# Splitting and placing the first pair of heads by other engines and two queues, and loading the overflow tile count earlier

### What is the reference?

```
# attention over 2 x 8 heads, 768 positions, 64 dimensions, with 6 hash bits
q_bits = (einsum('bhsd,dk->bhsk', q, proj) > 0)        # k_bits likewise
mask   = q_bucket[:, :, :, None] == k_bucket[:, :, None, :]
scores = where(mask, (q @ k.T) / sqrt(64), -1e9)
attn   = softmax(scores) @ v                            # to (1536, 512)
# dense layer
h = x @ w_in; g = h * clip(h + 3, 0, 6) / 6; x = g @ w_out
# second layer: 8 experts, each token goes to its two best
logits = x @ w_gate + log1p(exp(x @ w_noise)) * noise
out[token] += weight * (relu(x[token] @ w1[e]) @ w2[e])  # for both experts
```

### What does the change do?

For the first pair alone, ScalarE makes the high parts (with the scale of q inside the instruction), VectorE the low parts; TensorE hashes q and k in turn into two banks. VectorE zeroes one pair of pad tiles ahead of this and multiplies the bits of k; GpSimd zeroes the other six. SyncE's queue places q and its bits, ScalarE's queue k and its bits. The first scores wait for the first head's eight copies, the second head's are counted apart. The loads of v and of the second pair stand behind the placements. Every engine loads the tile count into its register beside the routing (SyncE behind its first load of rows, GpSimd behind its scatters, the others before the first expert), and the branch at the end uses that register. The diff, cut to its core (each remaining engine gets its `extra = overflow_tiles(...)` in the same manner, and a wait on all of `aug_ready` becomes `placed(...)`):

```diff
@@ -210,6 +210,8 @@
         v_high = sem("v_high")
         v_split = sem("v_split")
         pads_zeroed = sem("pads_zeroed")
+        own_pads = sem("own_pads")
+        first_placed = sem("first_placed")
         small_loaded = sem("small_loaded")
         aug_ready = [sem(f"aug_ready{r}") for r in range(2)]
         k_bits_ready = sem("k_bits_ready")
@@ -335,6 +337,10 @@
 
             return 2 * each * m + (each * (r + 1) + plus)
 
+        def placed(r, times):
+
+            return aug_ready[r], 16 * QK_DMAS * times - (16 * QK_DMAS // 2 if r == 0 else 0)
+
         def run_of(m, g):
 
             return BODY // RUN * m + g // RUN, g // RUN % 2, g % RUN
@@ -403,10 +409,13 @@
                 return lastT_h[:, f, :], lastT_l[:, f, :]
             return hT_h[:, n % 2, :], hT_l[:, n % 2, :]
 
-        def over_overflow(eng, tile):
+        def overflow_tiles(eng):
 
             eng.wait_ge(tables_ready, 1)
-            extra = eng.value_load(tiles_i[0:1, 0:1], min_val=0, max_val=OVT)
+            return eng.value_load(tiles_i[0:1, 0:1], min_val=0, max_val=OVT)
+
+        def over_overflow(eng, extra, tile):
+
             with eng.If(extra > 0):
                 with eng.Fori(0, OVT) as j:
                     with eng.If(extra > j):
@@ -431,6 +440,14 @@
                 for h in range(2):
                     sp.dma_start(tiles[n][h][D:KMASK, :].bitcast(FP32),
                                  rows[row + h * 32:row + h * 32 + 2 * NBITS, :]).then_inc(aug_ready[n], 16)
+
+            def first_q(h):
+                placed_h = (first_placed, aug_ready[0])[h]
+                for tiles, row, part in ((q_hl, 0, q_pair_h), (q_hm, 0, q_pair_h), (q_hl, D, q_pair_l)):
+                    if part is q_pair_l:
+                        sp.wait_ge(q_split, 1)
+                    sp.dma_start(tiles[0][h][row:row + D, :].bitcast(FP32),
+                                 part[h * D:(h + 1) * D, :].bitcast(FP32)).then_inc(placed_h, 16)
 
             def place_q(n, pair):
                 sp.wait_ge(q_split, pair + 1)
@@ -480,13 +497,17 @@
 
             sp.dma_start(proj_f, proj).then_inc(proj_loaded, 16)
             load_all(0)
+            sp.wait_ge(q_high, 1)
+            first_q(0)
+            first_q(1)
+            sp.wait_ge(bits_ready, 2)
+            sp.wait_ge(pads_zeroed, 2)
+            for h in range(2):
+                sp.dma_start(q_hm[0][h][D:KMASK, :].bitcast(FP32), bits[h * 32:h * 32 + 2 * NBITS, :]) \
+                    .then_inc((first_placed, aug_ready[0])[h], 16)
             load(v_raw, v_in, 0, v_loaded)
-            sp.wait_ge(pads_zeroed, 1)
-            place_q(0, 0)
-            place_k(0, 0)
+            sp.wait_ge(k_split, 1)
             load_all(1)
-            place_q_bits(0, 0)
-            place_k_bits(0, 0)
             sp.wait_ge(const_ready, 1)
 
             def body(m):
@@ -575,6 +596,7 @@
                 load_piece(k)
             sp.wait_ge(low_scattered, 16 * NT)
             load_rows(0)
+            extra = overflow_tiles(sp)
             sp.wait_ge(high_scattered, 16 * NT)
             for e in range(NE - 1):
                 if e >= 1:
@@ -622,22 +644,21 @@
             nc.gpsimd.iota(token_i, pattern=[[S, B], [1, SC]], base=0, channel_multiplier=SC)
             nc.gpsimd.iota(step_i, pattern=[[P, NT]], base=CAP, channel_multiplier=0).then_inc(ident_ready, 1)
 
-            pool.wait_ge(ident_ready, 4)
-            for r in range(2):
+            for tiles in (k_lm[0], q_hm[1], k_lm[1]):
+                pool.wait_ge(ident_ready, 4)
                 for h in range(2):
-                    nc.gpsimd.memset(q_hm[r][h][D:P, :].bitcast(FP32), 0.0)
-                    last = nc.gpsimd.memset(k_lm[r][h][D:P, :].bitcast(FP32), 0.0)
-            last.then_inc(pads_zeroed, 1)
-            pool.wait_ge(pads_zeroed, 1)
+                    last = nc.gpsimd.memset(tiles[h][D:P, :].bitcast(FP32), 0.0)
+                last.then_inc(own_pads if tiles is q_hm[1] else pads_zeroed, 1)
 
             def scale_q(pair):
                 pool.wait_ge(q_loaded, 16 * pair + 16)
                 nc.gpsimd.tensor_scalar(q_raw, q_raw, -SCALE, 0.0, ALU.mult, ALU.add).then_inc(q_scaled, 1)
 
             def high_q(pair):
-                pool.wait_ge(q_scaled, pair + 1)
-                if pair >= 1:
-                    pool.wait_ge(aug_ready[(pair - 1) % 2], 16 * QK_DMAS * ((pair + 1) // 2))
+                pool.wait_ge(q_scaled, pair)
+                pool.wait_ge(*placed((pair - 1) % 2, (pair + 1) // 2))
+                if pair == 1:
+                    pool.wait_ge(first_placed, 16 * QK_DMAS // 2)
                 nc.gpsimd.tensor_scalar(q_pair_h, q_raw, 1.0, 0.0, ALU.mult, ALU.add).then_inc(q_high, 1)
 
             def low_q(pair):
@@ -706,12 +727,8 @@
                 nc.gpsimd.tensor_tensor(x0T_l[:, at], o_sum, x0T_h[:, at].bitcast(FP32), ALU.subtract) \
                     .then_inc(x0_low, 1)
 
-            scale_q(0)
-            high_q(0)
-            low_q(0)
-            high_k(0)
-            low_k(0)
-            spread_bits(0)
+            pool.wait_ge(own_pads, 1)
+            pool.wait_ge(pads_zeroed, 3)
             for h in range(2):
                 split_v(h, 0)
 
@@ -816,6 +834,24 @@
             for i in range(2):
                 nc.scalar.activation(proj_h[:, i, :], proj_f[:, i, :], ACT.Copy, scale=(-1.0, 1.0)[i]) \
                     .then_inc(proj_high, 1)
+
+            act.wait_ge(q_loaded, 16)
+            nc.scalar.activation(q_pair_h, q_raw, ACT.Copy, scale=-SCALE).then_inc(q_high, 1)
+            act.wait_ge(k_loaded, 16)
+            nc.scalar.copy(k_pair_h, k_raw).then_inc(k_high, 1)
+            act.wait_ge(k_high, 1)
+            for h in range(2):
+                for tiles, row, part in ((k_hh, 0, k_pair_h), (k_hh, D, k_pair_h), (k_lm, 0, k_pair_l)):
+                    if part is k_pair_l:
+                        act.wait_ge(k_split, 1)
+                    act.dma_start(tiles[0][h][row:row + D, :].bitcast(FP32),
+                                  part[h * D:(h + 1) * D, :].bitcast(FP32)) \
+                        .then_inc((first_placed, aug_ready[0])[h], 16)
+            act.wait_ge(pads_zeroed, 2)
+            act.wait_ge(k_bits_ready, 1)
+            for h in range(2):
+                act.dma_start(k_lm[0][h][D:KMASK, :].bitcast(FP32), bits[KROW + h * 32:KROW + h * 32 + 2 * NBITS, :]) \
+                    .then_inc((first_placed, aug_ready[0])[h], 16)
 
             def load_small():
                 act.dma_start(wg_sb, w_gates).then_inc(small_loaded, 16)
@@ -1017,6 +1054,17 @@
                 for n, (lhsT, rhs) in enumerate(pairs):
                     ins = mm(o, lhsT, rhs, start=first and n == 0, stop=last and n == len(pairs) - 1)
                 return ins
+
+            def first_hashes():
+                for i, (high, low, split) in enumerate(((q_pair_h, q_pair_l, q_split), (k_pair_h, k_pair_l, k_split))):
+                    pe.wait_ge(split, 1)
+                    for half, bank in enumerate((MISC, PVB)):
+                        cols = slice(half * HALF, (half + 1) * HALF)
+                        ins = products(banks[:, bank, 0:HALF],
+                                       [(proj_h[:, i, :], high[:, cols]), (proj_h[:, i, :], low[:, cols]),
+                                        (proj_l[:, i, :], high[:, cols])], i == 0, i == 1)
+                        if i == 1:
+                            ins.then_inc(hash_ready, 1)
 
             def hashes(half, drained=None, normed=None):
 
@@ -1078,6 +1126,8 @@
 
                 run, _, _ = run_of(m, g)
                 pe.wait_ge(diag_ready, 2 * run + 2)
+                if is_first(m) and g < RUN:
+                    pe.wait_ge(const_ready, 1)
                 if not (is_first(m) and g < RUN):
                     pe.wait_ge(o_normed, run)
                 products(banks[:, bank, 0:HALF], [(ones_r, d.rearrange("p u q -> p (u q)")) for d in (diag_h, diag_l)]) \
@@ -1085,11 +1135,8 @@
 
             pe.wait_ge(ident_ready, 2)
             pe.wait_ge(proj_ready, 2)
-            pe.wait_ge(q_split, 1)
-            pe.wait_ge(k_split, 1)
-            hashes(0)
-            hashes(1, 1)
-            pe.wait_ge(aug_ready[0], 16 * QK_DMAS)
+            first_hashes()
+            pe.wait_ge(first_placed, 16 * QK_DMAS // 2)
             scores(0, 0, 0, 0, True)
 
             def body(m):
@@ -1102,7 +1149,9 @@
                             r2, c2 = ((g + 1) // STEPS) % 2, (g + 1) % STEPS
                             if c2 == 0:
 
-                                pe.wait_ge(aug_ready[r2], 16 * QK_DMAS * (m + (1 if r2 == 1 else 2)))
+                                pe.wait_ge(*placed(r2, m + (1 if r2 == 1 else 2)))
+                            if is_first(m) and g + 1 == RUN:
+                                pe.wait_ge(*placed(0, 1))
                             scores(n + 1, (g + 1) % 2, r2, c2, is_first(m) and g == 0)
                         half = hash_in(m, r, c)
```

(56 more changed lines are left out.)

### What does the profiler show before the change?

How to read it: one execution, slowest core, us unless ns; L and a number is a source line. 1 busy time by engine, 2 the same in 40 slices (tenths; PEclk the granted TensorE clock), 3 DMA queues, 4 the chain that set the end, 5 groups by cost and what they waited for, 6 DMA issues and landing times.

```text
span 907.4 us, 13778 instructions
## 1 busy us (share of the span) xinstructions
PE 826.9 (91%) x4600; PEld 762.7 (84%) x4600; DVE 519.6 (57%) x1015; ACT 431.7 (48%) x822; POOL 293.8 (32%) x377
## 2 busy tenths in 40 slices
PE   2799999999989999999999980399999999999994
PEld 1699999999978888888888860399999999999982
DVE  1599999999955546444644544145464554645520
ACT  0488888888855446444544430134333333433310
POOL 6587788878430000000000004601322413224131
PEclk9999999999999999999999995599999999999997
DMA  5767797777345334222223204644654746546120
GB/s 156 182 193 212 195 271 206 213 210 172 115 133 208 98 108 173 86 92 92 95 92 93 81 25 164 220 153 127 211 165 147 211 137 208 169 135 197 27 77 27
DMA packets 60105, 133.35 MB, mean 147 GB/s; under 512 B 9464, under 2 KB 12792, under 8 KB 60048
## 3 DMA queue, kind: packets, MB, share of 16 engines
q1 hardware_dynamic: 52080, 114.20, 42.8%
q0 software_dynamic: 7680, 18.18, 6.0%
q10 hardware_dynamic: 288, 0.25, 0.1%
HBM read 80.87 MB, written 27.40 MB: 119 GB/s over the span
## 4 chain that ended last, share of the span: by engine, by line
PE 88%; DMA 2%; DVE 2%; POOL 2%; SPq 2%; issue 2%; ACT 0%; POOLq 0%; DVEq 0%
PE banks L1018 78%; PE banks L1055 7%; PE banks L1260 1%; PE banks L1247 1%; SPq L427 1%; DMA xs<-x_sorted 1%; POOL x_sorted L764 1%; DMA wo_raw<-in_moe_w_out_dram 1%; DMA o_main<-o_odd 0%; PE banks L1174 0%; DMA k_lm<-bits 0%; DMA x_sorted<-x_all,sl_lo 0%; POOL k_lm L629 0%; POOL q_hm L628 0%; SPq L432 0%
## 5 line engine op out<-in xcount | busy, mean ns | idle before, releaser
L1018 PE MATMUL banks<-xT_h,experts 128*128 128x400 f32 x512 | 144.9, 348 | 1.2 <-DVE xT_l L1364 1.2
L1018 PE MATMUL banks<-hT_h,experts 128*128 128x400 f32 x448 | 120.1, 349 | 0.0
L781 POOL DMA_INDIRECT out_dram<-y_sb,put_at x32 | 41.3, 1290 | 200.8 <-DVE y_sb L1678 148.9
L1403 DVE TENSOR_SCALAR_CACHE_REDUCE probs<-banks 128x768 f32<-128x768 f32 x96 | 91.9, 958 | 23.9 <-PE banks L1018 20.6
L764 POOL DMA_INDIRECT x_sorted<-x_all,sl_lo x12 | 12.0, 1002 | 288.3 <-DVE sl_hi L1613 284.9
L831 ACT ACTIVATE probs<-probs,neg_max 128x768 f32<-128x768 f32 x96 | 91.2, 950 | 28.7 <-DVE probs L1403 27.8
L970 ACT ACTIVATE hT_h<-banks 128x400 fp32r<-128x400 f32 x56 | 28.3, 505 | 152.3 <-PE banks L1018 152.3
L840 ACT CAST pT_h<-banks 128x384 fp32r<-128x384 f32 x192 | 83.0, 485 | 35.9 <-PE banks L1055 35.7
L1364 DVE SCALAR_TENSOR_TENSOR pT_l<-banks,pT_h 128x384 fp32r<-128x384 f32 x192 | 97.2, 548 | 4.1 <-ACT pT_h L840 3.7
L1018 PEld LDWEIGHTS banks<-xT_h,experts 128*128 128x128 f32 x512 | 96.8, 191 | 1.6 <-DVE xT_l L1364 1.5
L1635 DVE SCALAR_TENSOR_TENSOR hT_l<-banks,hT_h 128x400 fp32r<-128x400 f32 x56 | 32.2, 575 | 105.9 <-ACT hT_h L970 105.9
(11 more groups left out here) (200 smaller groups left out, 1810.9 us busy)
## 6 DMA issues: line engine op xcount, KB each, us to landing
stage_all<-in_moe_w_dram SPq DMA_DIRECT2D x64, 512.0 KB, 3.9
wi_raw<-in_moe_w_in_dram SPq DMA_DIRECT2D x48, 256.0 KB, 2.9
wo_raw<-in_moe_w_out_dram SPq DMA_DIRECT2D x48, 256.0 KB, 2.7
x_sorted<-empty_row SPq DMA_DIRECT2D x7, 1548.0 KB, 6.7
xs<-x_sorted SPq DMA_DIRECT2D x16, 403.1 KB
k_hh<-k_pair_h SPq DMA_DIRECT2D x32, 192.0 KB
q_raw<-in_q_dram SPq DMA_DIRECT2D x8, 384.0 KB, 4.8
k_raw<-in_k_dram SPq DMA_DIRECT2D x8, 384.0 KB, 5.4
```

Source lines behind the costliest of these rows:

```text
L781: return nc.gpsimd.indirect_dma_start(out=out, out_offset=bass.IndirectOffsetOnAxis(ap=at, axis=0), in_=src, in_offset=None, bounds_check= ...
L1018: ins = mm(o, lhsT, rhs, start=first and n == 0, stop=last and n == len(pairs) - 1)
L1403: nc.vector.tensor_scalar(probs[i].rearrange("p (h n) -> p h n", h=2), banks[:, g % 2 * 2:g % 2 * 2 + 2, 0:HALF], MASKED, None, ALU.min, A ...
```

### What were the times without the change?

| | |
|---|---|
| time, median of three runs | 908.44 us |
| profiled execution, time | 909.15 us |
| profiled execution, span | 907.4 us |
| TensorE matmul busy | 826.9 us (91%) |
| VectorE, ScalarE, GpSimd busy | 519.6, 431.7, 293.8 us |
| chain that ended last: TensorE's share | 88% |
| first scores of attention | 28.30 us |
| mean clock granted to TensorE | 0.968 |
| last scatter issued by GpSimd | 895.97 us, for 0.99 us |
| SyncE's last waits | on the scatters until between 899 and 900 us, then 6.7 us at the end of the block |

### What was predicted before the run?

The prediction took TensorE to bound the kernel nearly everywhere, 826.9 of 907.4 us busy. Its sum was 908.44 - 10.8 (earlier first scores) + 0.5 (stall) - 1.0 (end) = 897.1 us; it forecast 897.0, range 894.0 to 901.0.

### What happened to the run time?

New time over old: 0.9887, so faster.

The changed kernel takes 898.63 us (median of four runs, 897.5 to 899.2) against 908.43 us (908.01 to 910.18): ratio 0.9887, 95% interval 0.987 to 0.9904, or 9.8 us less. The forecast was 897.0 us, 894 to 901. Its profiled execution took 899.07 us with a span of 897.1, against 909.15 and 907.4.

What follows compares the result with a forecast made beforehand.

Steps and rivals of the forecast that it cites:

- The step on the split: At the start, ScalarE and VectorE split when loads land (6.0, 7.3 us): parts done about 8 (q), 9.5 to 10 (k).
- the length of the copying: Before the first scores: 2.36 MB of placements take 9.3 us from about 7.5; scores at 17.5 instead of 28.3, 10.8 us off.
- the 0.5 us of stall: In attention: the second pair's split ends about 11 us after the first scores instead of 9.3, costing 0.5 us.
- A second queue adds no bandwidth: In the first pair's placements: a second queue adds no bandwidth, the DMA share being 0.96 already.
- The way to a slower kernel that the prediction named: In attention: placements and late loads collide, pair 1's tiles come late, PV sums wait for v: 12 us back, 910; slower 0.01.
- The end: After the last scatter: SyncE's tile-count load stands before the closing barrier; taking it away saves 1.0 us, at most 1.7.

### Why was the prediction right, and where its terms missed?

**The cause.** The kernel got faster because TensorE's first scores start 8.70 us earlier (19.60 instead of 28.30 us), and everything behind them is TensorE's own work and shifts along: attention takes 222.8 us from there against 223.1. A smaller part, 0.85 us, comes at the end of the program. The prediction said both. Its terms add up to 11.3 us and 897.1; it forecast 897.0, and 898.63 were measured, 9.8 us less than before and inside its 894 to 901.

**Where the 8.7 us come from.** They have two halves. The first copy of a part is issued at 5.21 us instead of 11.85, 6.64 us earlier, and from there to the first scores it takes 14.4 us instead of 16.5, 2.1 less (two other kernels with these copies took 13.6 and 13.7, so this is good to some 0.8 us). Of the earlier issue, with the split alone put back on GpSimd the first copy went out at 8.65: about 3.4 us belong to ScalarE and VectorE doing the split. The other 3.2 were not tested apart but can be read in that trace: 1.3 are GpSimd having fewer pads ahead of its split (6.87 against 8.14), 1.9 are q's high part being copied without waiting for its low part. At the first scores that same run was 2.8 us behind and the whole kernel took 901.98 us. The second half is mostly an order: with the second pair's loads again ahead of the first pair's bits the first scores came 1.9 us later (901.59 us). In the kernel before, moving those loads behind the bits, and nothing else, brought them 2.4 us forward and gave 906.11 us. From the first copy's issue to the first scores that kernel took 14.0 us, no more than the changed one with its two queues and its wait for one head. In the changed kernel, waiting for both heads made the first scores 1.3 us later, but the delay was gone by the last scatter of the one execution traced, while the median rose by 3.3 us. These parts overlap and don't add up exactly.

**The step on the split was right in kind, and too late by a bit.** The prediction had q landing at 6.0 us and the low parts of q and k ready at about 8 and 9.5 to 10. It took 4.8 us, the median landing time of three loads of q. The first one meets empty queues: in the trace of before the first two loads of q took 3.3 and 4.8 us, and in the changed kernel ScalarE began on q at 4.34. The parts were ready at 6.17 and 7.25. VectorE's 0.96 us on 768 columns was the duration counted on, ScalarE's 0.84 a little less than the 0.94. The Trainium skill's GPSIMD Engine Reference, section "Engine selection", puts GpSimd at about twice VectorE's time for two-input elementwise work; the trace agrees, 1.80 against 0.96 us.

**The step that failed is the length of the copying.** The prediction took 2.36 MB at 254 GB/s, 9.3 us from 7.5, with the bits 0.5 us behind them, and had the first scores at 17.5 us, 10.0 after the start of copying. They came at 19.60, 14.4 after the first copy's issue at 5.21. The 254 GB/s was the best of the four-microsecond windows of the start. With the DMA engines full (share 0.96 to 1.07) the windows from 8 to 18 us gave 203, 292, 214, 243 and 235 GB/s, on average 237; at that rate the 9.3 us become 9.9, only 0.6 more. The rest lies at the two ends: 171 GB/s and a share of 0.78 from 6 to 8 us, and 5.18 us from issue to landing for the last bits that the first scores wait for, where the sum had 0.5. How much of those 5.18 us is waiting behind other transfers stays open. With the loads of v and of the second pair held back until the first head had landed, the first scores came at 18.72, but counted from the first copy's issue that is 13.7 us, and a kernel that had the loads in their place took 13.6. And in the kernel with the loads held back the DMA share was 0.67 from 16 to 18 us, so the engines were not full while its last bits were on their way.

**Some of the closeness is luck.** The first copy left at 5.21 us where the sum had the copying begin at 7.5, and the stretch from there took 4.4 us longer than the 10.0 forecast. The two errors have opposite signs: at the first scores 2.1 us were left of them, and the 0.5 us of stall that did not come took a part of that back.

**"A second queue adds no bandwidth" was right, but it is not free to leave out.** With all copies on one queue the first scores came at 19.62. The Trainium skill's page DMA: Bandwidth & Descriptors says in "Issuing engines are not separate DMA queues" that transfers from several engines run on the same 16 DMA engines and that issuing from more than one saves only issuing time. The trace agrees, 19.62 against 19.60 us. What the second queue saves is SyncE's time: without it v's load went out at 18.82 instead of 14.35, and VectorE then waited 1.4 us for `den_eps`, a small GpSimd instruction for the first softmax denominators that stands behind v's split. The kernel took 899.98 us, 1.35 above the changed one, with intervals that overlap.

**The 0.5 us counted for a late second pair did not show.** k's low part of the second pair was ready at 29.65 us, 10.0 after the first scores, where the prediction had 11, and TensorE has no wait for it. The stall that does threaten is another one: that of `den_eps` in GpSimd's program order. It ran at 27.48 us, 7.9 after the first scores, and cost nothing. With all copies on one queue, and with the loads held back, it ran 10.5 and 10.9 us after them, and VectorE waited 1.4 and 1.7 us (9.2 and 0.4 us with the split put back on GpSimd). The way to a slower kernel that the prediction named, late loads that make the second pair's tiles late and leave the products of the softmax weights with v waiting for v, for 12 us, showed in neither: v and the second pair came late there, and what waited was `den_eps`. In the second of them the granted clock then fell to 0.50 from 32 to 34 us, which cost TensorE about 1.4 us more.

**The end was right.** The prediction counted 1.0 us for SyncE's load of the tile count; it is 0.85. With the load back at the branch the time from the last scatter to the end of the span was again 11.43 us, against 10.58. The loads placed beside the routing cost nothing that the trace shows: from the first scatter to the first expert's transposes it is 25.9 us with them and 26.1 with the load back at the branch.

**Left open.** Single profiled executions differ by about 1 us in stretches that the change does not touch. From the first scatter to the first expert's transposes it is 25.0 us before, 25.9 after and 24.7 with the wait for both heads. The last of these kernels is also 3.3 us above the changed one in the median, while its traced execution is as fast as the changed kernel's. Nothing here settles the difference.

### What carries over to other kernels?

Where the start of a kernel is a chain of preparation, ask first when the first byte of the bulk transfer leaves, and what stands ahead of the last, smallest transfer that the main engine waits for: moving one pair of loads behind four copies of 36 KB gave a quarter of this gain with no other edit (2.4 of 9.8 us). Price a burst of transfers by the mean of full windows and add the landing of the last one behind a backlog, not the rate of the best window. And when an early transfer is put off, follow the engine that consumes it through its program order, since an unrelated small instruction further down may be the one that others wait for.

### What was not expected of the hardware?

In its first microseconds TensorE ran at half pace whatever the granted clock of the records: in the kernel before the score matmuls of 384 columns followed each other every 0.32 us from 28.30 to 33.6 us at a granted clock of 1.00 (2.4 GHz) in the windows, and every 0.17 us from 34.3 on. In the changed kernel TensorE ran no matmul from 10.5 to 19.6 us, the granted clock was 0.50 (1.2 GHz) from 14 to 24 us, and the same 0.32 us turned into 0.17 at 24.5 us, 4.9 us after the first scores. The windows of the changed kernel:

```profile
22.00:24.00 2.00, 2.00 (x8) 1.62 (x8) 1.23 (x5) 1.47 (x3) 1.92 (x3) 0.50 0.00 2
24.00:26.00 2.00, 1.71 (x13) 1.39 (x11) 1.96 (x5) 2.00 (x5) 1.92 (x2) 1.00 0.71 195
```

So the longer pause at half clock cost nothing against before, where full pace came 6.0 us after the first scores. The copies inside SBUF also run slower than the loads from HBM with the DMA engines equally full: 203 to 243 GB/s in four of the five full windows of copies (292 in the fifth), and 358 from 18 to 20 us, where the three loads ran.
